# Attention over channels and two gated layers in one kernel: q and k in chunks of two tiles, norms in four columns, w_in1 in four buffers behind v

### What is the reference?

```python
B, N, C = (1, 6016, 256)          # q, k, v; d_ff is 2048
qn = q / (np.linalg.norm(q, axis=1, keepdims=True) + 1e-06)
kn = k / (np.linalg.norm(k, axis=1, keepdims=True) + 1e-06)
s = kn.transpose(0, 2, 1) @ qn / tau            # 256 x 256
s = s - s.max(-1, keepdims=True)
a = np.exp(s)
a /= a.sum(-1, keepdims=True) + 1e-09
x = (v @ a).reshape(B * S, D)
h = x @ w_in                                     # first layer
x = (h * np.clip(h + 3.0, 0.0, 6.0) / 6.0) @ w_out
h = np.maximum(x @ w_in2, 0.0)                   # second layer
out = h * h @ w_out2
```

### Which lines change?

q and k are loaded in one chunk of one tile and 23 of two, instead of chunks of up to four. Eight chunks of two tiles (16 tiles) are split into high and low parts instead of three of four (12 tiles), in a ring of four buffers instead of two. The last addition of squares writes to `norm_sq`; the reduction over it is left to TensorE, which sums q's norms into columns (two for q, two for k) ahead of the last two chunks of scores, and later spreads the inverse norms of q back into rows by a product with a diagonal matrix. v's first block is loaded ahead of all of w_in1, and w_in1's four quarters have a buffer each. The tables of Sqrt and Exp are loaded by small calls earlier in ScalarE's list. The splits of w_in1 and of the first block of x are put in other places in the lists of ScalarE, VectorE and GpSimd; two of VectorE's x splits now stand behind the combinations of the first fold.

```diff
-QK_TILES = 4
+QK_TILES = 2
 SQ_RING = 3
+SPLIT_RING = 4
 X_POOL = 4
 WARM_START = 4
 WARM_SOFTMAX = 8
-WARM_SPLIT = 5
+WARM_SPLIT = 2
...
-    sizes = [1, 2] + [QK_TILES] * ((TILES - 3) // QK_TILES - 1) + [(TILES - 3) % QK_TILES + 3, 1]
-    assert sum(sizes) == TILES and max(sizes) <= QK_TILES
+    sizes = [1] + [QK_TILES] * ((TILES - 1) // QK_TILES)
+    assert sum(sizes) == TILES
     loads = [(sum(sizes[:c]), n) for c, n in enumerate(sizes)]
-    split_loads = [4, 6, 8]
-    order = sorted(range(len(loads)), key=lambda c: c + 2.5 * (c in split_loads))
-    squares = [(c, j, min(2, n - j)) for c, (t, n) in enumerate(loads) for j in range(0, n, 2)]
-    squares_of = [sum(1 for s in squares if s[0] <= c) for c in range(len(loads))]
+    split_loads = [5, 7, 9, 11, 13, 15, 17, 19]
+    order = sorted(range(len(loads)), key=lambda c: c + 1.5 * (c in split_loads))
...
+        norm_sq = at(102, "norm_sq", [P, 2, 2, C], F32)
+        norm = at(144, "norm", [P, 2 * KC], F32)
+        inv_norm = at(144.0625, "inv_norm", [P, 2 * KC], F32)
+        inv_diag = at(145, "inv_diag", [P, KC, P], F32)
+        inv_row = at(146, "inv_row", [P, C], F32)
...
-        w_in1_raw = at(122, "w_in1_raw", [P, 2, KC, BANK], F32)
-        qk_hi = at(148, "qk_hi", [P, 2, 2, QK_TILES, C], F32R)
-        qk_lo = at(164, "qk_lo", [P, 2, 2, QK_TILES, C], F32R)
+        w_in1_raw = [at(kb, f"w_in1_raw{g}", [P, KC, BANK], F32) for g, kb in enumerate((124, 128, 108, 112))]
+        qk_hi = at(148, "qk_hi", [P, SPLIT_RING, 2, QK_TILES, C], F32R)
+        qk_lo = at(164, "qk_lo", [P, SPLIT_RING, 2, QK_TILES, C], F32R)
...
+            load_v(0)
             for g in range(QUARTERS):
-                if g >= 2:
-                    sp.wait_ge(w_in1_lo_ready, g - 1)
-                sp.dma_start(w_in1_raw[:, g % 2], w_in1_rows[g]).then_inc(w_in1_loaded[g], 16)
-                if g == 1:
-                    load_v(0)
+                sp.dma_start(w_in1_raw[g][:, :, :], w_in1_rows[g]).then_inc(w_in1_loaded[g], 16)
             sp.wait_ge(w_in1_lo_ready, QUARTERS)
             sp.wait_ge(scored, len(loads))
-            sp.wait_ge(squared, len(squares))
+            sp.wait_ge(squared, len(loads))
...
                 pool.wait_ge(qk_hi_ready, s + 1)
-                if s >= 2:
-                    pool.wait_ge(scored, order.index(split_loads[s - 2]) + 1)
-                nc.gpsimd.tensor_tensor(qk_lo[:, s % 2], qk[c][:, :], qk_hi[:, s % 2].bitcast(F32),
+                if s >= SPLIT_RING:
+                    pool.wait_ge(scored, order.index(split_loads[s - SPLIT_RING]) + 1)
+                nc.gpsimd.tensor_tensor(qk_lo[:, s % SPLIT_RING], qk[c][:, :], qk_hi[:, s % SPLIT_RING].bitcast(F32),
                                         ALU.subtract).then_inc(qk_lo_ready, 1)
...
                 w_in1_low(g)
+            combine_x0(2, 2, 0)
             w_in1_low(3)
-            combine_x0(2, 2, 0)
...
             def sum_squares():
-                pe.wait_ge(summed, len(squares) + 1)
-                nc.tensor.matmul(sums[:, 0, 0:C], ones[:, :], norm_sq[:, 0:C], start=True, stop=True)
+                pe.wait_ge(summed, len(loads))
+                for x in range(2):
+                    for m in range(KC):
+                        for n in range(2):
+                            row = norm_sq[:, x, n, :]
+                            part = row[:, m * P:(m + 1) * P] if x == 0 else half_of(row, m)
+                            mm = nc.tensor.matmul(sums[:, 1, KC * x + m:KC * x + m + 1], part, ones[:, 0:1],
+                                                  start=(n == 0), stop=(n == 1))
+                mm.then_inc(norms_summed, 1)
+
+            def spread_inverse():
+                pe.wait_ge(diag_ready, KC)
                 for m in range(KC):
-                    mm = nc.tensor.matmul(sums[:, 1, m:m + 1], half_of(norm_sq[:, C:2 * C], m),
-                                          ones[:, 0:1], start=True, stop=True)
-                mm.then_inc(norms_summed, 1)
-
-            for c in order:
-                if c == len(loads) - 2:
+                    mm = nc.tensor.matmul(sums[:, 0, m * P:(m + 1) * P], ones[:, :], inv_diag[:, m, :],
+                                          start=True, stop=True)
+                mm.then_inc(inv_spread, 1)
+
+            for at_, c in enumerate(order):
+                if at_ == SUMS_AT:
                     sum_squares()
+                if at_ == SPREAD_AT:
+                    spread_inverse()
...
+            nc.scalar.activation(early_root[:, :], ones[:, 0:1], ACT.Sqrt)
+            for c, (t, n) in enumerate(loads):
                 act.wait_ge(qk_loaded[c], 32)
-                if c in split_loads and j == 0:
+                if c in split_loads:
                     i = split_loads.index(c)
-                    if i >= 2:
-                        act.wait_ge(scored, order.index(split_loads[i - 2]) + 1)
-                    nc.scalar.activation(qk_hi[:, i % 2], qk[c][:, :], ACT.Copy).then_inc(qk_hi_ready, 1)
-                if s >= SQ_RING:
-                    act.wait_ge(summed, s - SQ_RING + 1)
-                nc.scalar.activation(sq[:, s % SQ_RING, :, 0:n, :], qk[c][:, :, j:j + n, :], ACT.Square) \
-                    .then_inc(squared, 1)
+                    if i >= SPLIT_RING:
+                        act.wait_ge(scored, order.index(split_loads[i - SPLIT_RING]) + 1)
+                    nc.scalar.activation(qk_hi[:, i % SPLIT_RING], qk[c][:, :], ACT.Copy).then_inc(qk_hi_ready, 1)
+                if c >= SQ_RING:
+                    act.wait_ge(summed, c - SQ_RING + 1)
+                nc.scalar.activation(sq[:, c % SQ_RING, :, 0:n, :], qk[c][:, :], ACT.Square).then_inc(squared, 1)
...
-            nc.scalar.activation(early_root[:, :], ones[:, 0:1], ACT.Sqrt)
-            for g in range(2):
-                split_w_in1(g)
-            act.wait_ge(norm_step, 2)
+            act.wait_ge(norm_step, 1)
             nc.scalar.activation(norm[:, :], norm[:, :], ACT.Sqrt).then_inc(root_ready, 1)
-
-            split_w_in1(2)
-            split_w_in1(3)
-            split_x(0, 0)
+            nc.scalar.activation(early_exp[:, :], ones[:, 0:1], ACT.Exp)
+            split_w_in1(0)
+            act.wait_ge(inv_spread, 1)
+            nc.scalar.activation(inv_row[:, :], sums[:, 0, 0:C], ACT.Copy).then_inc(inv_row_ready, 1)
+            split_w_in1(1)
+
             for m in range(KC):
                 act.wait_ge(scores_scaled, m + 1)
                 nc.scalar.activation(att[:, m, :], att[:, m, :], ACT.Exp, bias=neg_max[:, m:m + 1],
@@ -639,8 +652,10 @@
                 act.wait_ge(att_turned, m + 1)
                 nc.scalar.activation(att_T_hi[:, :, m * P:(m + 1) * P], turned[m].rearrange("p (j i) -> p j i", j=KC),
                                      ACT.Copy).then_inc(att_T_hi_ready, 1)
-            for i in range(1, 4):
-                split_x(0, i)
+            split_w_in1(2)
+            split_x(0, 0)
+            split_x(0, 1)
+            split_w_in1(3)
...
-            split_x(0, 4)
+            split_x(0, 2)
             act.wait_ge(w0_combined, 1)
             nc.scalar.activation(wi_hi[:, 0, A22:A12 + 1, :], halves[1], ACT.Copy,
                                  scale=inv_sum[:, 1:2]).then_inc(w0_hi_ready, 1)
-            split_x(0, 5)
+            split_x(0, 3)
             act.wait_ge(w0_combined, 4)
             nc.scalar.activation(wi_hi[:, 0, S1:S4 + 1, :], wr[0][:, 4:8, :], ACT.Copy).then_inc(w0_hi_ready, 1)
-            split_x(0, 6)
+            split_x(0, 4)
...
             read_fold(1)
+            split_x(0, 5)
             read_fold(2)
+            split_x(0, 6)
...
-            for s, (c, j, n) in enumerate(squares):
-                dve.wait_ge(squared, s + 1)
-                if s > 0:
-                    dve.wait_ge(summed, s)
+            for c, (t, n) in enumerate(loads):
+                dve.wait_ge(squared, c + 1)
+                if c > 0:
+                    dve.wait_ge(summed, c)
                 else:
                     dve.wait_ge(sum_zeroed, 1)
-                nc.vector.tensor_tensor(sq_sum[:, :, 0:n, :], sq_sum[:, :, 0:n, :], sq[:, s % SQ_RING, :, 0:n, :],
+                to = sq_sum[:, :, 0:n, :] if c < len(loads) - 1 else norm_sq[:, :, :, :]
+                nc.vector.tensor_tensor(to, sq_sum[:, :, 0:n, :], sq[:, c % SQ_RING, :, 0:n, :],
                                         ALU.add).then_inc(summed, 1)
-            dve.wait_ge(summed, len(squares))
-            nc.vector.tensor_reduce(norm_sq[:, :].rearrange("p (x c) -> p x c", c=C),
-                                    sq_sum.rearrange("p x n c -> p x c n"), AX_X, ALU.add).then_inc(summed, 1)
-            turn_v(0, 0, 0)
-            turn_v(0, 0, 1)
...
+                if s == 0 and i == 3:
+                    dve.wait_ge(w_in1_lo_ready, QUARTERS)
...
-            nc.vector.tensor_scalar(norm[:, 0:C], sums[:, 0, 0:C], 1e-34, None, ALU.max).then_inc(norm_step, 1)
```

(81 more changed lines are left out.)

### What does the profiler show before the change?

How to read it: one execution, slowest core, us unless ns; L and a number is a source line. 1 busy time by engine, 2 the same in 40 slices (tenths; PEclk the granted TensorE clock), 3 DMA queues, 4 the chain that set the end, 5 groups by cost and what they waited for, 6 DMA issues and landing times.

```text
span 1044.7 us, 13573 instructions
## 1 busy us (share of the span) xinstructions
PE 1027.7 (98%) x4624; PEld 863.0 (83%) x4624; DVE 786.3 (75%) x1201; ACT 668.1 (64%) x1120; POOL 144.7 (14%) x171
## 2 busy tenths in 40 slices
PE   8989999999999999999999999999999999999997
PEld 7867788888888888888998878888888888888996
DVE  5968877877877777877867787787687787787765
ACT  6667666766666666666766666665665666665663
POOL 3479600000000000100145630000000000000000
PEclk9999999999999999999999999999999999999999
DMA  9721101101101101111012201002003003100101
GB/s 354 241 80 41 41 1 41 41 1 41 41 1 41 36 0 41 31 41 41 1 41 81 78 9 41 1 23 60 1 0 81 1 1 77 41 1 1 41 1 35
DMA packets 68836, 46.21 MB, mean 44 GB/s; under 512 B 51104, under 2 KB 60832, under 8 KB 68768
## 3 DMA queue, kind: packets, MB, share of 16 engines
q1 hardware_dynamic: 68768, 45.36, 14.7%
HBM read 33.03 MB, written 12.32 MB: 43 GB/s over the span
## 4 chain that ended last, share of the span: by engine, by line
PE 85%; POOL 4%; DMA 3%; DVE 3%; ACT 2%; issue 1%; SPq 1%; DVEq 0%; POOLq 0%; ACTq 0%
PE acc L528 15%; PE acc L532 15%; PE acc L529 15%; PE bank_bc L505 8%; PE bank_bc L507 7%; PE bank_bc L506 7%; PE bank_a L505 4%; PE bank_a L506 4%; PE bank_a L507 4%; PE bank_e L507 2%; PE bank_e L505 2%; PE bank_e L506 2%; POOL wi_lo L379 2%; DVE bank_bc L787 1%; DMA wu<-w_in_dram 1%; DMA wo_raw<-w_out_dram 1%
## 5 line engine op out<-in xcount | busy, mean ns | idle before, releaser
L928 DVE TENSOR_TENSOR gated_lo<-gated,gated_hi 128x512 fp32r<-128x512 f32 (+1 forms) x384 | 270.2, 705 | 118.1 <-ACT gated_hi L718 117.6
L532 PE MATMUL acc<-gated_lo,wo_hi 128*128 128x512 f32 (+1 forms) x768 | 296.1, 386 | 0.2 <-DVE gated_lo L928 0.2
L528 PE MATMUL acc<-gated_hi,wo_lo 128*128 128x512 f32 (+1 forms) x768 | 296.0, 385 | 0.1
L529 PE MATMUL acc<-gated_hi,wo_hi 128*128 128x512 f32 (+1 forms) x768 | 295.8, 385 | 0.0
L718 ACT ACTIVATE gated_hi<-gated 128x512 fp32r<-128x512 f32 (+1 forms) x384 | 236.1, 616 | 29.7 <-PE acc L532 28.0
L532 PEld LDWEIGHTS acc<-gated_lo,wo_hi 128*128 128x128 f32 x768 | 144.2, 188 | 28.3 <-DVE gated_lo L928 1.0
L528 PEld LDWEIGHTS acc<-gated_hi,wo_lo 128*128 128x128 f32 x768 | 144.2, 188 | 27.4 <-ACT gated_hi L718 0.5
L529 PEld LDWEIGHTS acc<-gated_hi,wo_hi 128*128 128x128 f32 x768 | 144.2, 188 | 26.9
L505 PE MATMUL bank_bc<-xs_hi,wi_hi 128*128 128x512 f32 (+1 forms) x384 | 149.1, 388 | 1.7 <-DVE bank_bc L940 1.1
L506 PE MATMUL bank_bc<-xs_lo,wi_hi 128*128 128x512 f32 (+1 forms) x384 | 148.0, 385 | 0.0
L507 PE MATMUL bank_bc<-xs_hi,wi_lo 128*128 128x512 f32 (+1 forms) x384 | 148.0, 385 | 0.0
(11 more groups left out here) (127 smaller groups left out, 1338.2 us busy)
## 6 DMA issues: line engine op xcount, KB each, us to landing
qk<-q_dram SPq DMA_DIRECT2D x10, 512.0 KB, 11.6
qk<-k_dram SPq DMA_DIRECT2D x10, 512.0 KB, 12.6
v_raw<-v_dram SPq DMA_DIRECT2D x40, 128.0 KB, 3.3
y_dram<-y_sb SPq DMA_DIRECT2D x10, 512.0 KB, 2.6
xr<-y_dram SPq DMA_DIRECT2D x10, 512.0 KB, 5.0
out_dram<-out_sb SPq DMA_DIRECT2D x40, 128.0 KB, 2.6
w_in_raw<-w_in_dram SPq DMA_DIRECT2D x4, 512.0 KB, 8.4
w_out_raw<-w_out_dram SPq DMA_DIRECT2D x1, 2048.0 KB, 8.4
```

Source lines behind the costliest of these rows:

```text
L528: nc.tensor.matmul(to, wo_lo[:, f, cols], gated_hi[:, tile, 0:n], start=(upper and g == 0), stop=False)
L529: nc.tensor.matmul(to, wo_hi[:, f, cols], gated_hi[:, tile, 0:n], start=False, stop=False)
L532: mm = nc.tensor.matmul(to, wo_hi[:, f, cols], gated_lo[:, tile, 0:n], start=False, stop=(not upper and g == GROUPS - 1))
L928: nc.vector.tensor_tensor(gated_lo[:, tile, 0:n], gated[:, tile, 0:n], gated_hi[:, tile, 0:n].bitcast(F32), ALU.subtract) \
```

### How long did it take before?

| | before |
|---|---|
| median time (three runs) | 1046.56 us (1045.65 to 1046.82) |
| the profiled execution's own time | 1046.79 us |
| span of its profile | 1044.7 us |
| TensorE matmul busy | 1027.7 us, 98% |
| VectorE busy | 786.3 us, 75% |
| ScalarE busy | 668.1 us, 64% |
| GpSimd busy | 144.7 us, 14% |
| mean granted TensorE clock | 0.997 |

### Did it help?

Change in run time: -0.17%.

The changed kernel took 1044.26 us (median of 14 runs, 1043.26 to 1047.83) against 1046.74 us for the kernel before (14 runs): a ratio of 0.9983, 95% interval 0.9976 to 0.9990, so about 1.8 us faster by the ratio and 2.5 by the medians. The forecast was 5.5 us. One execution of the kernel before took 1287.37 us, and the ratio leaves it out as a slow one.

The account below looks back on a forecast made before the run. The prediction took TensorE (98% busy) as the bound, with gains only where it stands still: 1046.6 - 6.5 (Exp sooner) + 1.0 (GpSimd's shortfall) = 1041.1 us, between 1038.5 and 1044.3.

Parts of the forecast that it names:

- The direction: Whole kernel: faster with chance 0.87, no change 0.08, slower 0.05.
- The softmax comes sooner: Between scores and first fold: Exp near 48.3 instead of 54.88 us, 6.5 us sooner, 5.3 of it after the last score.
- the guessed 1.2: At the scores: they end about 1.2 us sooner, through transfers of two tiles and four more tiles in split form.
- GpSimd gains only about 3 us: GpSimd's list to weight group 2: about 3 us sooner where TensorE gains 6.5, a shortfall of 3.5 us.
- the 1 us taken off for it: Ahead of weight group 2: the part of GpSimd's 3.5 us shortfall its slack doesn't cover, guessed at 1 us.
- TensorE's full lead: From Exp on: TensorE gains 6.5 us, with only 1 us given back, for GpSimd ahead of group 2.

Follow-up runs that it names:

- both moves: Changed kernel with three x splits made by VectorE instead of GpSimd, and GpSimd's third w_in1 quarter held until VectorE's first two x splits: ratio 0.9988.
- the changed kernel with padding: Changed kernel with three unused GpSimd subtractions, 2.2 us together, ahead of its first weight combinations: ratio 0.9999 against the kernel before.

### Why was the prediction wrong?

The direction was right and the size was not: 5.5 us were forecast, and 1.8 (by the ratio) to 2.5 us (by the medians) came. The main cause is that GpSimd, whose results the weights and the next load wait for, came no sooner (90.17 us for weight group 3, 90.09 before), while TensorE came 6.8 us sooner.

**The softmax comes sooner: right, a little over-sized.** The prediction said that the wait of ScalarE for the third and fourth quarters of w_in1, with GpSimd's 4.70 us, a transfer of 4.45 us and a table load of 1.28 us ahead of Exp, would go, and Exp come 6.5 us sooner. It came 5.7 us sooner, at 49.21 instead of 54.88 us. Of the 0.8 us that lack, about half lies in the scores, which end 0.8 us sooner and not the guessed 1.2, and about half between the last score and Exp, 1.5 us instead of 1.0.

**The gap also cost clock, which the prediction left out.** In the kernel before TensorE stood idle for 5.2 us ahead of the turned attention matrix, and the windows of that kernel show the granted clock at half (1.2 of 2.4 GHz) right after it:

```profile
56.00:58.00 2.00, 2.00 (x12) 0.50 0.65 135
```

In the changed kernel the clock stays at full there, and its filler matmuls between the turn and the folds, two calls instead of five, take 0.61 us instead of 2.34. How much of that is the clock and how much the three calls fewer wasn't tried apart. The first fold comes 6.8 us sooner, more than Exp does. Up to this point the forecast held.

**The step that failed: "GpSimd gains only about 3 us", and the 1 us taken off for it.** The prediction let GpSimd's first weights come 3 us sooner where TensorE came 6.5 us sooner, and charged 1 us for the difference that GpSimd's slack wouldn't cover. GpSimd gained nothing. Its last x split ends at 67.95 us, as before (68.11), and the low parts of weight group 2 at 83.66 (before 83.5). In the kernel before GpSimd had a slack of 3.0 us ahead of group 2, whose first product started at 86.5, and of 3.6 us ahead of the first contraction, the first product with w_out1. With TensorE early and GpSimd not, that was used up. TensorE waited 1.1 us for the first low part of w_out1 and 1.4 us for the weights of group 2. Its lead, the time by which the same matmul starts sooner than in the trace of the kernel before, fell from 4.5 us at group 0 to 2.6 at group 2.

The least slack lay one step on. The load of v's second block is issued when GpSimd has made the low parts of weight group 3, at 90.20 us (before 90.12). VectorE transposed its first tile at 99.92 us before and at 98.13 now, where it waited 0.77 us for the load, and TensorE 0.48 us for VectorE. Behind that the lead is 1.9 us, and it stays so to 476 us.

This is the main cause of the small gain, and it was tested by moving work and slack. With three x splits taken from GpSimd and given to VectorE the changed kernel went from a ratio of 0.9983 (0.9976 to 0.9990) to 0.9969 (0.9959 to 0.9979); the load was issued at 86.9 us, the waits for GpSimd were gone, and the lead at 160 us was 3.2. The same move in the kernel before gave 1.0005 (0.9996 to 1.0014). With about 2 us of unused GpSimd work added, the changed kernel went to 0.9999 (0.9989 to 1.0009), the load to 92.9 us and the lead at 160 us to -0.7: the whole gain was lost. The kernel before went to 1.0006 (0.9997 to 1.0014) with the same work. Each of these steps in time is little more than its noise; that all of them and the issue times in the traces go the same way is what carries the argument.

**Why GpSimd gained nothing: in part open.** Its three x splits go in turn behind VectorE's, and two of VectorE's had been put behind the combinations of the first fold. In the trace GpSimd stands 2.43 us for them, until 63.79 us. VectorE was itself late, because its two x combinations took 3.61 us where the same two had taken 1.48: the second ran for 2.82 us, from 52.73 to 55.55 us, beside a GpSimd subtraction from 52.60 to 55.01, and ended 0.5 us after it. With that subtraction held until VectorE was done, the two took 1.52 us, and the two x splits behind them 1.29 instead of 2.38. The Trainium skill, SBUF — State Buffer, section "Who interferes with whom", says that a VectorE instruction with two SBUF inputs and a GpSimd instruction that reads SBUF exclude each other and that the second to issue waits; these traces agree, as the later of the two here took 2.82 us instead of 0.7. But this doesn't explain GpSimd's lateness alone. With the subtraction held GpSimd's last x split still ended at 67.4 us, as VectorE's next two x splits then took 4.58 us beside GpSimd's last quarter of w_in1, where they had taken 1.28. What the new place of VectorE's two x splits costs by itself wasn't tried.

**The loss ahead of the first product, which the prediction hadn't in its sum.** VectorE's lateness also held the first product: TensorE waited 2.34 us for the low parts of weight group 0, and its lead fell from 6.8 to 4.5 us. The prediction carried TensorE's full lead past this point. It was not what set the time, though: with GpSimd's subtraction held back the lead at the first product was 7.9 us, and by 160 us it was 1.9 us, as in the changed kernel, with a ratio of 0.9985 (0.9976 to 0.9994). The load of v's second block had been issued at 90.1 us there too, and VectorE waited 1.25 us for it. The two losses lie one behind the other, and the later one counts.

**What stays open.** With both moves made, one trace kept 4.0 us of lead at 160 us and 3.7 at 1000, but the ratio was 0.9988 (0.9976 to 0.9999), no better than the change alone. In that trace TensorE no longer waited for GpSimd's weights, but 2.6 us for VectorE and 1.3 us for ScalarE between 50 and 200 us, so GpSimd isn't the only limit once the lead is near 8 us. Around the change of layer single traces lose up to 2.2 us of lead or gain up to 1.2; what sets that wasn't tried. Executions also spread more after the change: from 1043.3 to 1047.8 us in the changed kernel and from 1043.0 to 1049.1 with both moves, against 1045.7 to 1047.5 in 13 of the 14 executions of the kernel before, and no trace shows why.

### What carries over to other kernels?

When a change lets the bounding engine start sooner, follow each of the other engines' lists to the first thing that it must deliver: the gain is that of the latest list, and an engine without a wait on it today may have only just enough slack. A transfer that an engine's result releases belongs to its list too. Here 6.8 us of lead met a list that had 3 us of slack at the weights and about 2 at the load behind them, and moved by nothing. And a fixed duration from the old trace holds only for the old neighbours: two operations that never met before the change may hold each other up after it.

### What did the runs show of the hardware?

- A VectorE subtraction of two SBUF tensors (128x512), 0.7 us alone, took 2.82 us when a GpSimd subtraction of 2.41 us had started 0.13 us before it, and ended 0.5 us after that one did.
- After an idle time of 2.3 to 2.4 us on TensorE at the same place, ahead of the first product, the granted clock stayed at full in the traces of the changed kernel and of the changed kernel with padding, and fell to half for about 3 us in the trace with the x splits on VectorE, which cost 1.6 us of lead. In the trace with GpSimd's subtraction held it fell to half behind an idle time of only 1.9 us, ahead of the first contraction. One profile of a kernel with such a gap doesn't tell what the next execution pays.
